# The first two groups of attention decays prepared in another order, with an arctangent stage of their own

## What was changed

Group 0 goes tile by tile: as soon as one tile's two inputs have landed, ScalarE makes its guess and its square, VectorE its ratio, and after one table load the three arctangents run one by one (`first_guess`, `first_ratio`, `first_arctan`). The logarithms of group 0 and the guess of group 1 come behind them, between the roundings of the first three phases. The improved reciprocals of groups 0 and 1 are built in `logd` and their ratios in `recip`, so that the inputs stay for squares taken later. Group 1's arctangent (`second_arctan`) comes ahead of the first slot, but the phases of tiles 3, 4 and 5, the logarithms of group 1 and the guess of group 2 move into slot 0, the phases alternating with the slot's transposes and scores. Group 2's magnitude moves to slot 1 and its logarithm to slot 2. Folding, cosines and sines of group 0 are taken for all three tiles at once. In `phase`, the first matmul of tiles 1 and 2 no longer waits for the wrap of the tile before; only the carrying one does. ScalarE loads a function table five times ahead of slot 0 in place of three.

```diff
+        def first_guess(t):
+            act.wait_ge(a_first[t], 32)
+            x = recip[:, t, :]
+            nc.scalar.activation(x, ar[:, 0, t, :], ACT.Ln).then_inc(re_log, 1)
+            act.wait_ge(re_log, t + 1)
+            nc.scalar.activation(x, x, ACT.Exp, scale=-1.0).then_inc(guess, 1)
+            nc.scalar.activation(sq_im[:, t, :], ai[:, 0, t, :], ACT.Square).then_inc(squares, 1)
+
+        def first_arctan(t):
+            act.wait_ge(ratio, t + 1)
+            act.wait_ge(squares, G)
+            nc.scalar.activation(ai[:, 0, t, :], recip[:, t, :], ACT.Arctan, scale=-1.0).then_inc(angle, 1)
+
+        def second_arctan():
+            act.wait_ge(ratio, counted(1))
+            act.wait_ge(squares, squared(1) - 1)
+            nc.scalar.activation(flat(ai[:, 1, :, :]), flat(recip[:, :, :]), ACT.Arctan,
+                                 scale=-1.0).then_inc(angle, 1)
...
         act.preload_act_table_set("natural_log_exp_and_others")
         act.wait_ge(consts, 8)
-        reciprocal_guess(0)
+        for n in range(G):
+            first_guess(n)
+        act.preload_act_table_set("trig_and_small")
+        for n in range(G):
+            first_arctan(n)
+        round_phase(0, bank[1][:, 0:M])
         square_re(0)
-        square_im(0)
+        round_phase(1, bank[2][:, 0:M])
+        act.preload_act_table_set("natural_log_exp_and_others")
         magnitude_log(0)
+        round_phase(2, bank[3][:, 0:M])
         magnitude_inverse(0)
         reciprocal_guess(1)
+        fold(0, G, 1)
+        decays(0)
         act.preload_act_table_set("trig_and_small")
-        arctan(0)
+        cosines(0, G, 1)
+        sines(0, G)
+        square_im(1)
+        second_arctan()
+        act.preload_act_table_set("natural_log_exp_and_others")
         square_re(1)
-        square_im(1)
-        for n in range(G):
-            round_phase(n, bank[1 + n][:, 0:M])
-            fold(n, 1, n + 1)
-            cosines(n, 1, n + 1)
-            sines(n, 1)
-            if n == 0:
-                arctan(1)
-        act.preload_act_table_set("natural_log_exp_and_others")
-        decays(0)
-        magnitude_log(1)
-        magnitude_inverse(1)
-        for n in range(G, AHEAD):
-            round_phase(n, bank[1 + n][:, 0:M])
-        reciprocal_guess(2)
-        square_re(2)
-        square_im(2)
...
         def step(n):
...
+            if n == 2:
+                magnitude_log(2)
+                magnitude_inverse(2)
             if logging:
                 square_re(j + 3)
+            if n == 0:
+                round_phase(G, bank[0][:, 0:M])
             if inverting:
-                magnitude_log(j + 2)
+                magnitude_log(j + 2 if n else 1)
             copy_q(n, 1)
+            if n == 0:
+                round_phase(G + 1, bank[0][:, 0:M])
...
             if inverting:
-                magnitude_inverse(j + 2)
+                magnitude_inverse(j + 2 if n else 1)
+            if n == 0:
+                reciprocal_guess(2)
+                round_phase(AHEAD, bank[0][:, 0:M])
             if folding:
                 fold(G * (j + 1), 2, folds + 1)
+            if n == 0:
+                square_re(2)
+                square_im(2)
...
+        def first_ratio(t):
+            dve.wait_ge(a_first[t], 32)
+            dve.wait_ge(guess, t + 1)
+            r = logd[:, 0, t, :]
+            nc.vector.tensor_tensor(r, ar[:, 0, t, :], recip[:, t, :], ALU.mult).then_inc(guess_product, 1)
+            dve.wait_ge(guess_product, t + 1)
+            nc.vector.scalar_tensor_tensor(out=r, in0=r, scalar=2.0, in1=recip[:, t, :],
+                                           op0=ALU.subtract, op1=ALU.mult).then_inc(inverse, 1)
+            dve.wait_ge(inverse, t + 1)
+            nc.vector.tensor_tensor(recip[:, t, :], ai[:, 0, t, :], r, ALU.mult).then_inc(ratio, 1)
...
+        for n in range(G):
+            first_ratio(n)
         range_re(0)
-        guess_times(0)
-        invert(0)
+        wrap(0, bank[1][:, 0:M])
         magnitude(0)
-        take_ratio(0)
+        wrap(1, bank[2][:, 0:M])
+        range_re(1)
+        wrap(2, bank[3][:, 0:M])
         whole_log(0)
-        range_re(1)
-        guess_times(1)
-        invert(1)
-        wrap(0, bank[1][:, 0:M])
-        take_ratio(1)
-        wrap(1, bank[2][:, 0:M])
-        magnitude(1)
-        wrap(2, bank[3][:, 0:M])
-        k_side(0)
-        q_side(0)
-        whole_log(1)
-        for n in range(G, AHEAD):
-            wrap(n, bank[1 + n][:, 0:M])
-        range_re(2)
-        guess_times(2)
+        second_ratio()
+        k_side(0, begin=True)
+        q_side(0, begin=True)
+        k_side(0, end=True)
+        q_side(0, end=True)
+
+        def first_step():
+            k_side(1)
+            q_side(1)
+            magnitude(1)
+            wrap(G, bank[0][:, 0:M])
+            next_state(0)
+            wrap(G + 1, bank[0][:, 0:M])
+            whole_log(1)
+            mask(0, 0)
+            mask(0, 1)
+            range_re(2)
+            guess_times(2)
+            wrap(AHEAD, bank[0][:, 0:M])
+            invert(2)
+            take_ratio(2)
...
+            if n == 1:
+                magnitude(2)
+            if n == 2:
+                whole_log(2)
...
         def phase(n, dst):
-            pe.wait_ge(angle, n // G + 1)
+            pe.wait_ge(angle, n + 1 if n < G else counted(n // G))
...
-            pe.wait_ge(wrapped, n)
+            if n >= G:
+                pe.wait_ge(wrapped, n)
             mm(dst, upto_turns[:, :], tile(ai, n), start=True, stop=False)
+            if n < G:
+                pe.wait_ge(wrapped, n)
             mm(dst, carry_last[:, :], tile(ai, n - 1), start=False, stop=True).then_inc(phase_sum, 1)
...
         front_sums(0)
-        for n in range(G, AHEAD):
-            phase(n, bank[1 + n][:, 0:M])
         front_sums(1)
-        pe.wait_ge(wrapped, AHEAD)
+        pe.wait_ge(wrapped, G)
         for n in range(NT):
             turn_keys(n, 0)
             turn_keys(n, 1)
             turn_queries(n, 0)
             if n % C < C - 1:
                 outer(n)
+            if n == 0:
+                pe.wait_ge(exps, 2)
+                phase(G, bank[0][:, 0:M])
             if n > 0:
                 output(n - 1)
             turn_queries(n, 1)
-            if n + AHEAD < NT:
+            if n == 0:
+                phase(G + 1, bank[0][:, 0:M])
+            elif n + AHEAD < NT:
                 pe.wait_ge(exps, n + 2)
                 phase(n + AHEAD, bank[0][:, 0:M])
             score(n, 0)
             score(n, 1)
+            if n == 0:
+                phase(AHEAD, bank[0][:, 0:M])
```

More of the change, by code:

```diff
@@ L254, in build @@
     a_in = [sem("a_in0"), sem("a_in1")]
+    a_first = [sem(f"a_first{n}") for n in range(G)]
     squares = sem("squares")
@@ L358, in a_need, with counted, squared @@
     def a_need(j):
-        return 16 * 2 * G * (j // 2 + 1)
+        return 16 * 2 * G * (j // 2 + j % 2)
+    def counted(j):
+        return G + j
+    def squared(j):
+        return G + 1 + 2 * j
     def ring_need(n, each):
@@ L364, in trig_need @@
     def trig_need(n):
-        return n + 1 if n < G else G + n // G
+        return n // G + 1
     def flat(x):
@@ L465, in load_a @@
         def load_a(j, which=(0, 1)):
-            wait(sp, ratio, j - 1)
+            if j >= 2:
+                sp.wait_ge(ratio, counted(j - 2))
+                sp.wait_ge(squares, squared(j - 2))
+                sp.wait_ge(range_in, j - 1)
             if j >= 3:
@@ L472, in load_a @@
                 for n in range(G * j, G * (j + 1)):
-                    sp.dma_start(shape3(tile(t, n)), rows_of(x, n)).then_inc(a_in[j % 2], 16)
+                    sp.dma_start(shape3(tile(t, n)), rows_of(x, n)).then_inc(a_in[j % 2] if j else a_first[n], 16)
         def load_qk(n):
@@ L526, in _ @@
                 sp.wait_ge(log_ready, NG)
-                sp.wait_ge(ratio, NG)
+                sp.wait_ge(ratio, counted(NG - 1))
                 for kk in range(KC):
@@ L705, in _, with landed @@
         for n in range(G):
-            act.dma_start(shape3(tile(ai, n)), rows_of(a_im, n)).then_inc(a_in[0], 16)
+            act.dma_start(shape3(tile(ai, n)), rows_of(a_im, n)).then_inc(a_first[n], 16)
+        def first_guess(t):
[14 more added lines that the diff above has]
+                                 scale=-1.0).then_inc(angle, 1)
         def reciprocal_guess(j):
             act.wait_ge(a_in[j % 2], a_need(j))
-            wait(act, inverse, j)
+            act.wait_ge(inverse, counted(j - 1))
+            if j <= 2:
+                act.wait_ge(angle, counted(j - 1))
             nc.scalar.activation(flat(recip[:, :, :]), flat(ar[:, j % 2, :, :]), ACT.Ln).then_inc(re_log, 1)
-            act.wait_ge(re_log, j + 1)
+            act.wait_ge(re_log, counted(j))
             nc.scalar.activation(flat(recip[:, :, :]), flat(recip[:, :, :]), ACT.Exp,
                                  scale=-1.0).then_inc(guess, 1)
+        def landed(eng, j):
```

(102 more changed lines are left out.)

## What the kernel has to compute

```python
mag = np.sqrt(a_re * a_re + a_im * a_im)
scale = np.minimum(mag, 0.999) / (mag + 1e-06)
a_re_n, a_im_n = (a_re * scale, a_im * scale)
for t in range(S):
    ar, ai = (a_re_n[:, :, t, :, None], a_im_n[:, :, t, :, None])
    new_re = ar * S_re - ai * S_im
    new_im = ar * S_im + ai * S_re
    S_re, S_im = (new_re + k[:, :, t] (outer) v[:, :, t], new_im)
    y[:, :, t] = q[:, :, t] @ S_re
```

## The kernel as it stood

| what | us |
|---|---|
| median of three runs | 1059.62 |
| the profiled execution's own time | 1059.47 |
| span of the profiled execution | 1057.4 |
| TensorE busy in the span | 949.2 (90%) |
| TensorE busy, first 25 us | 0.83 |
| TensorE busy, 25 to 50 us | 14.00, granted clock 0.81 |
| ScalarE busy, 25 to 50 us | 14.52 |
| VectorE busy, 25 to 50 us | 12.49 |
| TensorE busy, 300 to 660 us | 360.00 |

### One profiled run, no edit

One profiled execution on the slowest core, in us unless ns is written; L12 is line 12 of the kernel. 1 busy time (PEld: TensorE's weight loads), 2 busy tenths in 40 slices (PEclk: granted clock), 3 DMA queues, 4 the chain that ended last, 5 costly groups with the idle time before them and its releaser, 6 DMA issues.

```text
span 1057.4 us, 22693 instructions
## 1 busy us (share of the span) xinstructions
PE 949.2 (90%) x7487; PEld 877.0 (83%) x7488; DVE 551.2 (52%) x952; ACT 570.9 (54%) x1054; POOL 257.4 (24%) x273
## 2 busy tenths in 40 slices
PE   0568888899799999999999999974799999999996
PEld 0357777788699999999999999974599999999995
DVE  4478888877675546564655565537122222322221
ACT  5677888776776666666666666640122222222221
POOL 0000000000054626262626262510122212221111
PEclk9889999999999999999999999985899999999998
DMA  9427766346366747473747374737787768770110
GB/s 172 66 49 113 115 114 108 54 83 184 117 200 219 238 138 244 133 254 121 246 132 247 130 245 134 251 109 237 248 264 246 245 193 261 250 245 30 39 39 2
DMA packets 209982, 172.26 MB, mean 163 GB/s; under 512 B 152583, under 2 KB 157762, under 8 KB 209536
## 3 DMA queue, kind: packets, MB, share of 16 engines
q1 hardware_dynamic: 202832, 160.01, 53.8%
q0 software_dynamic: 3968, 10.82, 3.2%
q10 hardware_dynamic: 3120, 0.59, 0.4%
HBM read 111.58 MB, written 61.18 MB: 163 GB/s over the span
## 4 chain that ended last, share of the span: by engine, by line
PE 76%; ACT 6%; DVE 5%; issue 5%; DMA 5%; SPq 1%; DVEq 0%; ACTq 0%; POOL 0%; POOLq 0%
PE bank L1586 19%; PE bank L1597 19%; PE bank L1726 12%; PE bank L1696 12%; DMA wexp<-expert_parts 3%; PE bank L1704 2%; PE bank L1550 2%; PE bank L1616 1%; PE bank L1490 1%; PE bank L1507 1%; PE bank L1497 1%; PE bank L1530 1%; PE bank L1672 1%; PE bank L1609 1%; DVE ai L1175 1%
## 5 line engine op out<-in xcount | busy, mean ns | idle before, releaser
L1404 DVE SCALAR_TENSOR_TENSOR rr<-bank,rr 128x384 f32<-128x384 f32 x128 | 71.4, 558 | 136.1 <-ACT rr L928 135.9
L1586 PE MATMUL bank<-x_hi,win_lo 128*128 (+1 forms) x384 | 132.9, 346 | 4.4 <-DVE range L1390 4.4
L995 ACT CAST hT_hi<-bank 128x512 fp32r<-128x512 f32 x62 | 33.3, 589 | 184.4 <-PE bank L1704 184.4
L661 POOL TENSOR_TENSOR ew_lo<-ew_raw,ew_hi 128x512 fp32r<-128x512 f32 x96 | 127.2, 1324 | 14.6 <-issue 6.8
L1597 PE MATMUL bank<-wout_hi,g_lo 128*128 128x384 f32 x384 | 128.8, 335 | 2.1 <-DVE g_lo L1409 2.1
L1586 PE MATMUL bank<-x_hi,win_hi 128*128 (+1 forms) x384 | 130.0, 339 | 0.0
L1586 PE MATMUL bank<-x_lo,win_hi 128*128 (+1 forms) x384 | 129.9, 338 | 0.0
L1597 PE MATMUL bank<-wout_hi,g_hi 128*128 128x384 f32 x384 | 128.7, 335 | 0.0
L1597 PE MATMUL bank<-wout_lo,g_hi 128*128 128x384 f32 x384 | 128.3, 334 | 0.0
L1726 PE MATMUL bank<-wexp,hT_hi 128*128 x496 | 126.6, 336 | 0.0
L659 POOL CAST ew_hi<-ew_raw 128x512 fp32r<-128x512 f32 x96 | 63.6, 663 | 251.8 <-DMA ew_raw<-in_moe_w 251.3
(11 more groups left out here) (193 smaller groups left out, 1941.0 us busy)
## 6 DMA issues: line engine op xcount, KB each, us to landing
wexp<-expert_parts SPq DMA_DIRECT2D x96, 512.0 KB, 4.7
ew_raw<-in_moe_w SPq DMA_DIRECT2D x96, 256.0 KB, 3.0
expert_parts<-ew_hi SPq DMA_DIRECT2D x96, 256.0 KB, 2.1
expert_parts<-ew_lo SPq DMA_DIRECT2D x96, 256.0 KB, 2.5
ar<-in_a_re SPq DMA_DIRECT2D x24, 192.0 KB, 4.6
qs<-in_q SPq DMA_DIRECT2D x24, 192.0 KB, 3.1
ks<-in_k SPq DMA_DIRECT2D x24, 192.0 KB, 4.0
vs<-in_v SPq DMA_DIRECT2D x24, 192.0 KB, 3.1
```

The lines of the kernel that those rows point to most:

```text
L661: nc.gpsimd.tensor_tensor(ew_lo[:, i % PB, :], ew_raw[:, i % PB, :], ew_hi.bitcast(F32)[:, i % PB, :], ALU.subtract).then_inc(piece_split, 1)
L1404: nc.vector.scalar_tensor_tensor(out=r, in0=bank[f % HB][:, 0:GT], scalar=TURN, in1=r, op0=ALU.mult, op1=ALU.mult).then_inc(g_full, 1)
L1586: last = mm(bank[f % HB][:, 0:GT], w[:, kk, f * P:(f + 1) * P], x[:, bass.ds(g * G, G), kk, :], start=(m == 0), stop=(m == len(parts) - 1))
```

## Timing with the edit

The edit saved 0.86% of the run time.

| | before | after |
|---|---|---|
| median, four runs each (us) | 1059.03 (1058.08 to 1059.64) | 1051.60 (1048.65 to 1052.53) |
| ratio | | 0.9914, 95% interval 0.9894 to 0.9934 |
| profiled execution, its own time (us) | 1059.47 | 1052.53 |
| its span (us), mean granted clock | 1057.4, 0.963 | 1050.7, 0.958 |

By these medians the change made the kernel 7.4 us faster, a quotient of 0.9930. The ratio in the table is not that quotient; its interval stands for 7.0 to 11.2 us, and 7.4 lies near the lower end. The profiled execution of the changed kernel happens to be the slowest of its four; their spans and clocks are 1046.8 us (0.964), 1049.5 (0.961), 1050.1 (0.960) and 1050.7 (0.958).

A forecast was written before the change was run, and what follows sets the result against it. At the start TensorE waits on a chain of dependent ScalarE and VectorE operations around short matmuls. 11.5 us won by slot 1 minus 4 lost in slot 2 gives 7.5 us: 1052 us, range 1047 to 1057.5.

The forecast's parts named there:

- First phase near 13 us: Ahead of the first slot: the first phase sum, at 24.17 us before, was estimated near 13 us, 11 us earlier.
- Third wrap near 21 us: Ahead of the first slot: the wrap at 36.15 us before comes near 21, the first matmul no longer waiting for the wrap.
- A table load on the way to the first arctangent: On ScalarE at the start: one function table load of 1.28 us, counted in the estimate of the first phase.
- The first slot grows from 15.9 us to about 22: Slot 0, its transposes starting near 32 us, carries three phases, two logarithms and a guess, growing to about 22 us.
- the next starts 11 to 12 us earlier: Slot 1's start after the longer slot 0: some 11 to 12 us earlier, entered in the sum as 11.5.
- The second slot hides the added magnitude: Slot 1: the magnitude moved there fits in VectorE's slack; no loss was entered in the sum.
- the key product comes about 5 us later: Slot 2 on VectorE: the key product stands behind the logarithm of group 2, about 5 us later, of which some 4 stay.
- What the start wins should reach the end: From about 300 us on TensorE is full, so the time won at the start should remain at the kernel's end.

## Looking back

### Why the prediction was right

Forecast were 1052 us, within 1047 to 1057.5; measured 1051.6, 7.4 us less than before by the medians. The main cause is the shorter chain of work ahead of the first attention slot: its transposes start at 30.07 us in place of 49.64, and of these 19.6 us the lead over the old kernel is still 10.5 at the fourth slot after it and 10.1 at the last of 24. Most of it is idle time: up to that slot ScalarE worked 27.93 of 49.64 us before and 22.96 of 30.07 after, so that 14.6 of the 19.6 us are waiting that is gone; the other 5.0 are work moved into the slots, the first of which grew by 5.5 for it.

No single edit carries it. With one part undone at a time, the start of that fourth slot fell back from 86.11 us: by 3.6 us with the logarithms of the first group put ahead of its arctangents again, by 4.0 with its three tiles prepared as one group, by 3.6 with the phases and logarithms moved back out of the slots, and by 3.5 with the first matmul of a phase waiting again for the wrap before it. They aren't shares that add up to 10.5, since the change also added work: two table loads, and a longer third slot. What folding, cosines and sines of three tiles at once do by themselves no run shows.

- First phase near 13 us: it started at 12.68. Third wrap near 21 us because a phase's first matmul no longer waits: it came at 20.15, and at 23.26 with that wait put back. Both steps held, but the reason given for the second is a small part of it: of the 16.0 us by which the wrap came earlier, 11.5 are the earlier first phase and about 3 the wait.
- A table load on the way to the first arctangent, charged with the 1.28 us that one took in the old trace: right. In the chain of the changed kernel a square ends at 10.20 + 0.51 = 10.71 us and the arctangent behind the load starts at 12.02, 1.31 us later; behind the other two loads of that chain the next operation starts 1.29 and 1.30 us after the load does. The Trainium skill ("ScalarE: Activation LUTs", section "What ACT_TABLE_LOAD costs") states about 1283 ns for the load and about 1380 ns of drain, 2.66 us for every switch; the trace agrees with the first figure and shows no second, so the measurement decides.
- The first slot grows from 15.9 us to about 22 and the next starts 11 to 12 us earlier: the slot took 21.38 us, but started at 30.07, not 32, so the next started 14.1 us earlier. This term, put at 11.5 in the sum, was 2.6 us too small; 1.9 of them are the earlier start and 0.6 the shorter slot.
- The second slot hides the added magnitude: it took 10.01 us before and 9.96 after. Right.
- In the third slot the key product comes about 5 us later behind the logarithm of group 2, and 4 us stay: the slot grew from 10.68 to 14.50 us, 3.8 in all. The size was right and the cause given is about half of it. With that logarithm moved behind the key and query products the slot still took 12.77 us: 1.7 us were VectorE's order, and 2.1 stayed. That these are the two operations more (1.20 and 1.26 us) that ScalarE does there is likely but not shown alone: with all the moved work back ahead of the first slot, the third took 10.09 us. The Trainium skill ("TensorE: Matmul & The Clock Gate", section "Architectural detail: the array is 16× 32×32, not 1× 128×128") states that the queues of ScalarE and VectorE are strictly first in, first out; the trace agrees: VectorE stood for 5.33 us, in the last 3.9 of them with a ready product behind the waiting one.
- "What the start wins should reach the end": not in the profiled execution. Its lead fell from 10.1 us at the last slot to 6.7 at the end; 2.6 of these 3.4 us went in the dense layer, most visibly at its start, where 8 matmuls fit in 2 us at half clock and 13 at full, and the changed kernel's trace has more such time. In the four runs of the changed kernel the span went from 1046.8 us at a mean granted clock of 0.964, which is 10.6 below the old trace's 1057.4 at 0.963, to 1050.7 at 0.958. The stretch from the dense layer's first matmul to the end is 781.7 us in the trace of the old kernel, 784.7 in that of the changed one, 784.6 to 784.8 in three of its variants, 783.4 with the wait put back and 782.0 with the logarithm moved. The clock at the dense layer's start isn't all of it: with the logarithms put ahead again that layer took only 1.1 us more than in the old trace, and the stage of the experts 2.0 more. Whether the change has a part in it, or only the moment at which the clock rises, stays open: no run set the two apart.

So that the forecast of 7.5 us met 7.4 so closely is luck: two errors cancel. The lead out of the attention was 2.6 to 3 us larger than forecast, and 3.4 us were lost behind it, which the forecast put at nothing. The measured gain itself is only known to lie between 7.0 and 11.2 us.

### What to carry to other kernels

Where a start-up chain passes between engines, look for the operation that the first consumer needs (here an arctangent), cut it to the smallest piece that has landed, and put work that feeds a later consumer behind it, into the time in which the engine would wait. Work moved from the start into later slots is not free: the move brought the second slot forward by 8.2 us, and 3.6 were left three slots later. Before placing a late operation, ask what stands behind it in the same engine's list; an operation that waits holds the ready ones behind it, here for 3.9 us.

### What was not expected of the hardware

The granted clock's column can be wrong in the first microseconds. In the kernel with the phase waits put back the granted clock reads 1.00 from 12 to 30 us, yet the same pair of matmuls takes 1.62 us there and 0.81 us in the changed kernel at 16.57 us. Durations, not that column, show which of the two levels (1.2 and 2.4 GHz) holds in the first microseconds. The changed kernel's pairs went from 1.62 to 0.81 us within its first three phases, while those with the waits put back stayed at 1.62 and 1.49. That packing the phase sums closer raised the clock sooner isn't shown: with the first group prepared as a whole they are packed the same, and the third pair still took 1.49 us. The Trainium skill ("TensorE: Matmul & The Clock Gate", section "What's actually happening") states that an idle TensorE stands at 1.2 GHz and that activity releases it to 2.4, with a moment of change that varies from run to run; the durations agree with the first, and the dense layer's start, a granted clock of 0.55 and 0.60 for 4 us in the old kernel's trace and 0.50 for 6 us in the changed one's, fits the second, though these are two kernels.
